# Jumping over the absent pairs in the attention loop's last pass, and loading the first expert's weights behind a store

**Profiler page.** The page is one execution under the profiler, slowest core; times in us unless marked ns, Lnnn a source line. Parts: engine busy times, 40 slices in busy tenths (PEclk is TensorE's granted clock), DMA queues, the critical chain, the costliest instruction groups (busy, mean ns, idle before and its releaser), DMA issues.

```text
span 887.2 us, 26561 instructions
## 1 busy us (share of the span) xinstructions
PE 848.4 (96%) x10769; PEld 777.4 (88%) x10770; DVE 469.2 (53%) x775; ACT 381.1 (43%) x735; POOL 205.4 (23%) x211
## 2 busy tenths in 40 slices
PE   5789999998899999999999999999999999999997
PEld 4688888897699999999998899899899899899897
DVE  6779999998954425342533931631631631631630
ACT  4457777787443324422433821621621521520520
POOL 4222222200168554525453001001001001001001
PEclk9989999999899999999999999999999999999999
DMA  8257666673254555345555110010010010000000
GB/s 301 78 211 254 252 247 252 250 275 93 99 171 165 172 170 174 131 134 169 172 131 166 37 45 27 0 44 27 0 44 27 0 44 27 0 9 27 1 10 27
DMA packets 43841, 98.97 MB, mean 112 GB/s; under 512 B 10720, under 2 KB 30688, under 8 KB 39840
## 3 DMA queue, kind: packets, MB, share of 16 engines
q1 hardware_dynamic: 39056, 85.98, 27.9%
q0 software_dynamic: 3776, 11.36, 4.3%
q10 hardware_dynamic: 976, 1.18, 0.4%
HBM read 83.74 MB, written 14.79 MB: 111 GB/s over the span
## 4 chain that ended last, share of the span: by engine, by line
PE 83%; DVE 8%; issue 3%; DMA 2%; SPq 1%; ACT 0%; DVEq 0%; POOL 0%; ACTq 0%; POOLq 0%
PE h_banks L1448 23%; PE y_banks L1458 23%; PE y_banks L1429 13%; PE h_banks L1410 12%; PE yt L371 3%; PE ms L405 2%; PE sc L313 2%; DVE St L688 2%; DMA x_rows<-xs 2%; DVE A L678 1%; PE ms L333 1%; PE sc L308 1%; PE xt_ps L1384 1%; PE ms L345 1%; DVE RK L635 1%
## 5 line engine op out<-in xcount | busy, mean ns | idle before, releaser
L1448 PE MATMUL h_banks<-yT,W 128*128 128x512 f32 x864 | 202.6, 395 | 0.0
L1458 PE MATMUL y_banks<-W,g 128*128 128x384 f32 x1152 | 200.8, 334 | 0.0
L1458 PEld LDWEIGHTS y_banks<-W,g 128*128 128x128 f32 x1152 | 200.0, 188 | 0.6
L1448 PEld LDWEIGHTS h_banks<-yT,W 128*128 128x128 f32 x864 | 161.8, 187 | 39.2
L1527 ACT ACTIVATE relu<-h_banks 128x512 f32<-128x512 f32 x96 | 57.7, 601 | 237.3 <-PE h_banks L1448 237.3
L1429 PE MATMUL y_banks<-h,W 128*128 128x432 f32 x576 | 116.5, 359 | 0.0
L1410 PE MATMUL h_banks<-xT,W 128*128 128x432 f32 x576 | 114.7, 359 | 1.6 <-ACT xT L1478 1.1
L1410 PEld LDWEIGHTS h_banks<-xT,W 128*128 128x128 f32 x576 | 108.1, 188 | 6.8 <-issue 1.6
L1429 PEld LDWEIGHTS y_banks<-h,W 128*128 128x128 f32 x576 | 106.8, 188 | 4.5
L1354 POOL DMA_INDIRECT out<-stage,ids_now x24 | 23.5, 978 | 353.8 <-DVE stage L1622 353.8
L1604 DVE TENSOR_TENSOR relu<-relu 128x512 f32<-128x512 f32 x96 | 66.5, 692 | 70.6 <-ACT g L1531 70.1
(11 more groups left out here) (174 smaller groups left out, 977.0 us busy)
## 6 DMA issues: line engine op xcount, KB each, us to landing
stage<-in_w SPq DMA_DIRECT2D x15, 1536.0 KB, 7.1
V<-in_vs SPq DMA_DIRECT2D x16, 1296.0 KB, 8.0
RK<-in_rkw SPq DMA_DIRECT2D x15, 1160.0 KB, 5.3
y_columns<-y_sb SPq DMA_DIRECT2D x8, 648.0 KB, 4.0
x_rows<-xs SPq DMA_DIRECT2D x32, 144.0 KB, 7.0
yb<-y_columns SPq DMA_DIRECT2D x5, 768.0 KB, 4.4
stage<-in_w_in SPq DMA_DIRECT2D x2, 1536.0 KB, 6.5
stage<-in_w_out SPq DMA_DIRECT2D x2, 1536.0 KB, 7.0
```

The costliest lines, as they stand in the source:

```text
L1448: ins = pe.matmul(h_ps[f % BANKS][:], w_in_of[wp][:, f // NF1, k, f % NF1 * P:(f % NF1 + 1) * P], yT[yp][:, k, :], start=(k == 0 and i == ...
L1458: ins = pe.matmul(y_ps[s % 2][:, 0:X], g[gp][:, f, s * P:(s + 1) * P], w_out_of[wp][:, f, :], start=(f == 0 and i == 0), stop=(f == NF2 - ...
```

**Starting point.**

| | before |
|---|---|
| time, median of three | 888.71 us |
| time of the profiled execution | 889.0 us |
| its span | 887.2 us |
| granted TensorE clock, mean | 0.991 |
| TensorE (PE) busy | 848.4 us (96%) |
| VectorE (DVE) busy | 469.2 us (53%) |
| ScalarE (ACT) busy | 381.1 us (43%) |
| GpSimd (POOL) busy | 205.4 us (23%) |
| chain that ended last, by engine | PE 83%, DVE 8%, issue 3%, DMA 2% |
| in that chain: DMA x_rows<-xs | 2% |

**Computes.**

```python
# attention: B, H, S, D = 4, 8, 768, 48
for t in range(S):
    cur = einsum('bhd,bhe->bhde', u * k[t], v[t])
    y[t] = einsum('bhd,bhde->bhe', r[t], state + cur)
    state = w[t][..., None] * state + einsum('bhd,bhe->bhde', k[t], v[t])
# x = y as 3072 rows of 384
# experts: E = 8, F = 1024
e_idx = argmax(x @ w_gate, axis=1)
gate_w = softmax(x @ w_gate)[e_idx]; eom = sigmoid(x @ w_output_gate)
for e in range(E):
    mask = e_idx == e
    out[mask] = gate_w[mask] * eom[mask, e] * (maximum(x[mask] @ w1[e], 0) @ w2[e])
# dense: 384 -> 2048 -> 384
result = (maximum(out @ w_in, 0) ** 2) @ w_out
```

**Modification.** In the loop's last pass each engine skips its work on pairs 16 and 17: the work is put into conditional blocks on `n < 7`, a comparison that each engine makes in every pass. TensorE passes seven such blocks in each pass, ScalarE seven, VectorE six. SyncE no longer waits for the first buffer at the end or raises the semaphore for it, and its two loads of the first expert's weights are issued one after the other behind the store of pairs 12 and 13, where they used to stand ahead of the loads of `V` for pairs 14 and 15.

```diff
--- before.py
+++ after.py
@@ -207,12 +207,11 @@
         for o in range(2, 4):
             rk_free(pair(last, o))
             sp.sem_inc(rk_loaded[o % 2], 16)
-            load_half(sp, stage, o - 2, (w1, w2)[o - 2][0], staged)
             v_free(pair(last, o - 2))
             load_v(pair(last, o))
         store_x(pair(last, 1), last)
-        rk_free(pair(last, 4))
-        sp.sem_inc(rk_loaded[0], 16)
+        for half in range(2):
+            load_half(sp, stage, half, (w1, w2)[half][0], staged)
         v_free(pair(last, 2))
         sp.sem_inc(v_loaded[0], 32)
         store_x(pair(last, 3), last + 1)
@@ -408,19 +407,36 @@
 
         def body(n, o):
             x, y, z, zz = (pair(n, o - d) for d in range(4))
-            scores(x, 0, z)
-            scores(y, 3)
+
+            more = n < N_PAIRS // 2 - 1
+            if o == 2:
+                with pe.If(more):
+                    scores(x, 0, z)
+                scores(y, 3)
+            else:
+                with pe.If(more):
+                    scores(x, 0, z)
+                    scores(y, 3)
             turn_k(z, zz)
             within(z, 0)
             within(z, 1)
             chunk_states(z)
-            scores(y, 4)
+            if o == 2:
+                scores(y, 4)
+            else:
+                with pe.If(more):
+                    scores(y, 4)
             for l in range(2, LEVELS):
                 within(z, l)
-            scores(x, 1)
+            with pe.If(more):
+                scores(x, 1)
             from_states(z)
-            scores(y, 5)
-            scores(x, 2)
+            if o == 2:
+                scores(y, 5)
+            with pe.If(more):
+                if o == 3:
+                    scores(y, 5)
+                scores(x, 2)
             turn_y(z)
 
         for s in range(2):
@@ -568,19 +584,39 @@
 
         def body(n, o):
             x1, x, y, z, zz = (pair(n, o - d) for d in range(-1, 4))
-            move_k(y, 3)
+
+            more = n < N_PAIRS // 2 - 1
+            if o == 2:
+                move_k(y, 3)
+            else:
+                with act.If(more):
+                    move_k(y, 3)
             spread_t(z, zz)
             copy_k_rows(z)
             copy_kv(z, zz)
-            move_k(x, 1)
-            move_k(y, 4)
-            copy_scores(y, 4)
-            scale_r(x1)
+            with act.If(more):
+                move_k(x, 1)
+                if o == 3:
+                    move_k(y, 4)
+                    copy_scores(y, 4)
+                    scale_r(x1)
+            if o == 2:
+                move_k(y, 4)
+                copy_scores(y, 4)
+                with act.If(more):
+                    scale_r(x1)
             copy_yt(z, zz)
-            move_r(x, z)
-            move_k(y, 5)
-            copy_scores(y, 5)
-            move_k(x, 2)
+            with act.If(more):
+                move_r(x, z)
+                if o == 3:
+                    move_k(y, 5)
+                    copy_scores(y, 5)
+                    move_k(x, 2)
+            if o == 2:
+                move_k(y, 5)
+                copy_scores(y, 5)
+                with act.If(more):
+                    move_k(x, 2)
             copy_x(z, y)
 
 
@@ -689,23 +725,51 @@
 
         def body(n, o):
             x, y, z = (pair(n, o - d) for d in range(3))
-            scale_k(y, 3)
-            scale_k(x, 0)
-            scale_r(y, 3)
-            mask_scores(y, 3)
-            scale_r(x, 0)
-            scale_k(x, 1)
-            mask_scores(x, 0, z)
-            scale_r(y, 4)
+
+            more = n < N_PAIRS // 2 - 1
+            if o == 2:
+                scale_k(y, 3)
+                with dve.If(more):
+                    scale_k(x, 0)
+                scale_r(y, 3)
+                mask_scores(y, 3)
+                with dve.If(more):
+                    scale_r(x, 0)
+                    scale_k(x, 1)
+                    mask_scores(x, 0, z)
+                scale_r(y, 4)
+            else:
+                with dve.If(more):
+                    scale_k(y, 3)
+                    scale_k(x, 0)
+                    scale_r(y, 3)
+                    mask_scores(y, 3)
+                    scale_r(x, 0)
+                    scale_k(x, 1)
+                    mask_scores(x, 0, z)
+                    scale_r(y, 4)
             pass_states(z)
-            scale_k(y, 4)
-            mask_scores(x, 1)
-            scale_r(x, 1)
-            scale_r(x, 2, z)
-            scale_k(y, 5)
-            scale_k(x, 2)
-            mask_scores(x, 2)
-            scale_r(y, 5)
+            if o == 2:
+                scale_k(y, 4)
+                with dve.If(more):
+                    mask_scores(x, 1)
+                    scale_r(x, 1)
+                    scale_r(x, 2, z)
+                scale_k(y, 5)
+                with dve.If(more):
+                    scale_k(x, 2)
+                    mask_scores(x, 2)
+                scale_r(y, 5)
+            else:
+                with dve.If(more):
+                    scale_k(y, 4)
+                    mask_scores(x, 1)
+                    scale_r(x, 1)
+                    scale_r(x, 2, z)
+                    scale_k(y, 5)
+                    scale_k(x, 2)
+                    mask_scores(x, 2)
+                    scale_r(y, 5)
 
         dve.wait_ge(masks_loaded, 16)
         a, b = pair(0, 0), pair(0, 1)
```

**Effect.** Change in run time: +2.1%.

The changed kernel takes 908.14 us, median of six runs (905.13, 905.26, 907.65, 908.63, 909.71 and 923.45); the kernel before takes 889.12 us in six runs beside them. The ratio is 1.0212, with a 95% interval of 1.0193 to 1.023: 19 us slower. The profiled execution has a span of 906.7 us against 887.2 us.

The account below looks back on a forecast made before the run. The prediction took a serial chain of one pair, not an engine's work, as the bound where the change acts. It summed -1.34 - 0.3 + 1.4 to -0.2 us, giving 888.3 us, range 885.0 to 893.0.

Parts of the forecast that it names:

- the store's wait: Last pass: ScalarE's copy to xs stops waiting for the store of x rows; 1.34 us goes through to the end.
- skipped work: Last pass: leaving out pairs 16 and 17 empties VectorE and TensorE beside the chain, saving only 0.3 us on it.
- the term for the added branches: All passes: seven, seven and six more branches cost 0.1 us in each of 14 earlier half-steps, 1.4 us.
- the loop's own branch: Attention loop: it costs nothing visible; VectorE idles 0.20 us at the pass's start, 0.19 us at its branchless middle.
- a chain of one pair: Last pass: serial turns, copies, scan and multiplications of one pair set the time, not any engine's work.
- The way to slower: Emptier TensorE loses clock in last pass or routing; with 0.3 us branches (4.2 us), about 894 us; slower over 0.5%: 0.16.

**Why the prediction was wrong.**

The forecast was 888.3 us, with a range of 885 to 893, from three terms: 1.34 us saved on the store's wait, 0.3 us saved by skipped work, 1.4 us paid for branches. (From 888.71 us these give 888.5; the 0.2 us between are not accounted for and change nothing.) It came out at 908.14 us, and none of the three terms explains the 19 us.

**The main cause** is that TensorE's loop code, fetched once in the loop's first pass, is fetched from memory again in a later one. The change makes that loop 18 instructions longer. In the profiled run the instruction queue moved nine more blocks of 16 KB in the third pass, TensorE stood still with no semaphore and no data to wait for (12.3 us in the chain of waits), and the pass took 16.7 us more. It is the length and the place of the code, and not the work of the branches: with no branch added and TensorE's loop only moved 18 instruction slots further into its block the kernel took 903.52 us (1.0171, 1.0141 to 1.02), with 32 slots 941.02 us, and three such reloads in the profiled execution; with the whole change in place but four matmuls in each half-step left out of TensorE's loop, so that it is 14 instructions shorter than before, it took 888.68 us against 888.85 beside it and fetched nothing again. With the conditional blocks on TensorE alone, nothing skipped, it took 906.55 us, nearly the whole loss.

**The step that failed** is the term for the added branches, 0.1 us in each of 14 half-steps, 1.4 us in all: it priced them by their time of execution alone, after the loop's own branch, whose cost did not show, and put the room that their code takes at nothing. As time of execution the size was near, though not spread as forecast. With thirteen branches a pass on ScalarE and VectorE the half-steps took 11.06 and 11.29 us as before (the kernel 888.79 us against 888.39), and TensorE's seven cost about 0.1 us a pass; some 0.8 to 1.3 us more come once, in the first pass. In the kernel with the whole change and the shorter loop the way from the first copy to `lgp` to the fourteenth took 151.32 us, against 149.52 with the loads moved alone: 1.8 us for all branches of seven passes. That kernel, which fetches nothing again, came out where the forecast's three terms put the change, 0.2 us below the one before. The room is what costs: 16.7 us in the one pass that was hit in the profiled run. The profile before could have asked the question: its instruction queue is busy in the first pass of the loop and then silent until 214 us, the end of the last, so a loop of 1814 instructions stays in TensorE's memory whole, and the kernel sets the place of that loop by hand (`pe.addr_align`).

The Trainium skill, "Runtime: NRT & Kernel Launch", section "Instruction fetch mechanics", gives TensorE 128 KiB for instructions, or 2048 of them, refilled in blocks of 16 KiB, or 256 instructions. The trace agrees in the size of a block (21 packets, 0.34 MB). By an estimate from these figures, for a loop that begins at the start of a block, the loop of before touches eight blocks and ends 22 instructions into the eighth, and that of the change 40 into it. The same section says that a taken branch to code outside the two blocks held at the time has to wait for a fetch. The 3.39 us stall at the jump back agrees with the wait; two blocks do not agree with the trace before, where the same jump was taken in pass after pass from 60 to 200 us with no packet in that queue.

**What is argued and not shown** is the last link. Nine blocks a burst fit a loop of eight and the one behind it: the block behind is fetched while TensorE is in the loop's last one, takes the place of the first, and each block that is fetched then drops the next that is needed. The two packets that come together ahead of the first stall fit that, and so does the kernel that was hit in its last pass, where a tenth packet followed the nine. What the lengthened loop and the loops that were only moved have in common is that their end reaches deeper into its last block. No trace shows which address was fetched. Nor do the runs tell why one pass is hit and not another: it was the third, the fifth and the eighth in three kernels whose loops reach about as deep into the last block (the change, the branches on TensorE alone, the shift by 18 slots), and the third, sixth and seventh in the one that reaches deeper.

**The wait for the store** was judged rightly: it had cost 1.34 us and is gone, and with the loads moved alone the half-step took 10.75 us instead of 11.93. That it goes through to the end of the kernel is not shown. The whole time was 887.98 against 888.39 us (0.9998, 0.9988 to 1.0009), which can't be told from nothing and allows a gain of 1.1 us at most.

**The skipped work** was put at 0.3 us on the chain. With the whole change in place and the reload out of the way (four matmuls in each half-step left out) the last pass took 21.10 us, against 21.28 with the loads moved alone: 0.2 us, of which the matmuls left out may be a part. It was right that the last pass is a chain of one pair and that emptying the engines beside it brings nearly nothing.

**The way to slower** that was named, a lost clock and dearer branches, to 894 us, was half there and far too small. (Branches of 0.3 us bring 891.3 us; the 2.7 us for the clock were not worked out.) In the last pass the mean granted clock was 0.66 from 220 to 225 us, and the turn of y took 3.24 us instead of 1.74. That is 1.5 us, and it ate the 1.34 us of the store. In the kernel with the shorter loop, which skips the same work, the same matmuls took 1.74 us, at a granted clock of 1.00 with TensorE busy for 3.17 of 5 us, so the loss doesn't come with every execution, and an emptier TensorE alone doesn't explain it. In the routing the clock was low before (0.68 from 230 to 240 us) and was no lower after the change (0.73 in the same stretch of work, 18.7 us later).

**What to carry to other kernels.**

Before a branch, an unrolled step or a few instructions are added to a long loop, look at the instruction queue of the trace: if it is busy in the first pass and silent afterwards, the loop lives in the engine's instruction memory, and its length and its place are a budget. Here 18 instructions more, or a shift by 18 slots with none more, cost 15 to 19 us. And work that is needless is worth leaving out only where it lies on the chain; here 132 of the last pass's 448 matmul calls and 13 us of VectorE's work (469.2 us busy before, 456.0 after) went for 0.2 us at most.

**What the runs showed of the hardware.**

- One reload of TensorE's loop (nine packets of 16 KB) costs 12.9 us (in the last pass) to 17.7 us (mean of three), though a packet takes about 1 us (nine of them took 1.5% of the time of 16 DMA engines over 42 us): the stalls at several blocks add up, with 3.4 to 3.7 us at the jump back.
- The pass that is hit differs from kernel to kernel, and reloads are more frequent the deeper the loop reaches. With 18 slots or instructions more the profiled executions have one each (902 to 909 us); one run of each of the three kernels took 919 to 926 us, which by the time would be two, but no trace shows it. With 32 slots more the profiled execution, the longest of four (921.59 to 948.46 us), has three. With the reach of before or less all runs but the one at a clock of 0.754 stayed below 893 us.
- Seven comparisons a pass with their blocks executed cost TensorE about 0.1 us, and thirteen on ScalarE and VectorE cost nothing to be seen.
- TensorE keeps a long loop: 1814 instructions went round from the second pass to the end of the eighth without one packet of instruction code between 56 and 214 us.
